# Recurrent attention and two MLPs: first chunks of all four batches first, head steps placed one by one

**Profiler page.** How to read it: one execution, slowest core, us unless ns; L and a number is a source line. 1 busy time by engine, 2 the same in 40 slices (tenths; PEclk the granted TensorE clock), 3 DMA queues, 4 the chain that set the end, 5 groups by cost and what they waited for, 6 DMA issues and landing times.

```text
span 1068.0 us, 18083 instructions
## 1 busy us (share of the span) xinstructions
PE 1024.9 (96%) x6966; PEld 917.3 (86%) x6966; DVE 681.1 (64%) x1326; ACT 583.1 (55%) x1095; POOL 2.8 (0%) x17
## 2 busy tenths in 40 slices
PE   1789999999999999999999999999999999999997
PEld 1678999998888888888888899999999999999996
DVE  5889988887777777777653366645445454454443
ACT  7879888776677666766452255423333233232322
POOL 1000000000000000000000000000000000000000
PEclk9979999999999999999999999999999999999999
DMA  6555433223223222421010053101001010010000
GB/s 114 123 119 111 77 68 54 45 61 52 38 38 67 38 38 43 84 39 23 1 38 1 1 178 127 45 1 60 1 19 41 1 60 1 14 47 1 30 1 33
DMA packets 176044, 51.57 MB, mean 48 GB/s; under 512 B 151504, under 2 KB 172112, under 8 KB 175952
## 3 DMA queue, kind: packets, MB, share of 16 engines
q1 hardware_dynamic: 175808, 50.15, 21.9%
q10 hardware_dynamic: 144, 0.20, 0.1%
HBM read 40.89 MB, written 9.44 MB: 47 GB/s over the span
## 4 chain that ended last, share of the span: by engine, by line
PE 90%; DVE 5%; ACT 3%; issue 1%; POOL 0%; POOLq 0%; DVEq 0%; ACTq 0%
PE ph L747 37%; PE acc L765 32%; PE even L765 5%; PE odd L855 3%; PE even L823 2%; PE odd L823 2%; PE even L815 2%; PE odd L815 2%; PE even L834 1%; PE chain L775 1%; PE even L843 1%; PE chain L799 1%; PE even L847 1%; PE even L838 1%; PE chain L789 1%
## 5 line engine op out<-in xcount | busy, mean ns | idle before, releaser
L747 PE MATMUL ph<-x_hi,w_hi 128*128 128x512 f32 (+2 forms) x624 | 239.1, 383 | 0.8 <-DVE x_lo L639 0.8
L503 DVE TENSOR_TENSOR g_lo<-gf,g_hi 128x512 fp32r<-128x512 f32 (+2 forms) x208 | 134.8, 648 | 164.4 <-ACT g_hi L319 164.3
L747 PE MATMUL ph<-x_hi,w_lo 128*128 128x512 f32 (+2 forms) x624 | 235.3, 377 | 0.0
L747 PE MATMUL ph<-x_lo,w_hi 128*128 128x512 f32 (+2 forms) x624 | 234.6, 376 | 0.0
L319 ACT CAST g_hi<-gf 128x512 fp32r<-128x512 f32 (+2 forms) x208 | 122.0, 586 | 171.4 <-PE even L765 128.4
L311 ACT ACTIVATE gx<-ph 128x512 f32<-128x512 f32 (+2 forms) x208 | 117.4, 564 | 140.9 <-PE ph L747 140.8
L747 PEld LDWEIGHTS ph<-x_hi,w_hi 128*128 128x128 f32 x624 | 117.4, 188 | 20.4 <-issue 5.6
L747 PEld LDWEIGHTS ph<-x_hi,w_lo 128*128 128x128 f32 x624 | 117.2, 188 | 19.6
L747 PEld LDWEIGHTS ph<-x_lo,w_hi 128*128 128x128 f32 x624 | 117.3, 188 | 15.5
L765 PE MATMUL acc<-g_hi,w_hi 128*128 128x512 f32 (+2 forms) x336 | 126.0, 375 | 0.6 <-DVE g_lo L503 0.6
L765 PE MATMUL acc<-g_hi,w_lo 128*128 128x512 f32 (+2 forms) x336 | 121.1, 360 | 0.0
(11 more groups left out here) (130 smaller groups left out, 1565.9 us busy)
## 6 DMA issues: line engine op xcount, KB each, us to landing
wraw<-in_moe_w_out SPq DMA_DIRECT2D x32, 192.0 KB
gate<-in_a_re SPq DMA_DIRECT2D x24, 192.0 KB, 3.1
gate<-in_a_im SPq DMA_DIRECT2D x24, 192.0 KB, 3.5
qk<-in_q SPq DMA_DIRECT2D x24, 192.0 KB, 3.0
qk<-in_k SPq DMA_DIRECT2D x24, 192.0 KB, 3.9
rot<-hidden SPq DMA_DIRECT2D x6, 768.0 KB, 6.0
out<-res SPq DMA_DIRECT2D x5, 768.0 KB, 4.3
vs<-in_v SPq DMA_DIRECT2D x24, 128.0 KB, 4.1
```

The costliest lines, as they stand in the source:

```text
L503: vec.tensor_tensor(gs[1][:, n % 2, 0:size], gf[:, n % 2, 0:size], gs[0][:, n % 2, 0:size].bitcast(F32), ALU.subtract).then_inc(g_lo, 1)
L747: ins = mm(ph[n % 2][:, 0:size], ws[hi][:, j, 0, kc * P:(kc + 1) * P], xs[lo][:, T % 2, kc, 0:size], start=i == 0, stop=i == KC * len(PART ...
```

**Old kernel.**

- median time, 3 runs: 1069.86 us (1066.51 to 1070.89)
- the profiled execution's own time: 1069.76 us
- its span: 1068.0 us
- mean granted TensorE clock: 0.991
- TensorE (PE) busy: 1024.9 us, 96%
- VectorE (DVE) busy: 681.1 us, 64%
- ScalarE (ACT) busy: 583.1 us, 55%
- TensorE waits, all releasers, the longest: 10.9 us, once, for VectorE
- from 80 to 120 us: PE, DVE, ACT busy: 37.66, 38.94, 35.95 us
- from 900 to 1000 us: PE, DVE, ACT busy: 100.00, 45.52, 31.65 us

**Reference program.**

```python
B, H, S, D = 4, 8, 768, 48          # q, k, v, a_re, a_im: (B, H, S, D)
mag = sqrt(a_re**2 + a_im**2)
scale = minimum(mag, 0.999) / (mag + 1e-6)
a_re_n, a_im_n = a_re * scale, a_im * scale
for t in range(S):
    S_re, S_im = ar * S_re - ai * S_im + outer(k_t, v_t), ar * S_im + ai * S_re
    y[:, :, t] = einsum('bhd,bhde->bhe', q_t, S_re)
x = y.transpose(0, 2, 1, 3).reshape(B * S, H * D)     # 3072 x 384
h = x @ moe_w_in;  x = maximum(0.01 * h, h) @ moe_w_out        # 384 -> 2048 -> 384
h = x @ moe2_w_in; out = elu(h) @ moe2_w_out                   # 384 -> 2048 -> 384
```

**Change tried.**

- Chunks are numbered position first: chunk m is position m // 4 of batch m % 4. So chunks 0 to 3 are the first chunks of the four batches, and each batch has a state of its own (`state[:, m % B]`). A first chunk has no state to read; its sum times its end decay is written straight into the state.
- The phase of a first chunk comes from one matmul with the triangular matrix `causal` and stays in rows = tokens; its end phase for the next chunk comes from matmuls with the last column of the identity. The two transposes and the scan are left out there.
- Chunk 1 works in buffers and banks that the MLP doesn't use yet (`res`, `gx`, `gf`, `acc`, `ph`), so that it waits for nothing of chunk 0.
- The steps of the first eight chunks and of the first 16 weight loads have places given one by one, in 64ths of a slot and for each engine by itself; the others follow at 256 units a chunk. The order of steps within a slot is another too.
- The gain goes in place over the squares, the end decay's two matmuls move from `decay_back` to `phase_back`, and `magd` is copied in a step of its own (`ends_out`).
- In the end ScalarE copies blocks 0 and 2 and VectorE 1 and 3; all three stores are issued by SyncE, where ScalarE issued the last one itself.

The core of the diff (comparable edits, `m` by `used(m)` in waits and buffers by `..._of(m)`, are cut):

```diff
-    HEAD, WLAG, XSTEP, WS, TB = 20, 3, 4, 2, TOK // P
+    FIRST, START, PACE, LEAD = -100090, 822, 64, 8
+    WLAG, XSTEP, WS, TB = 3, 4, 2, TOK // P
     CHUNKS = (2, 3, 4, 4, 4, 4, 3)
-    W0_SLOTS = (8, 9, 11, 13, 15, 16, 17, 18, 19, 21, 22, 23, 24, 26, 27, 30)
     assert sum(CHUNKS) == M and S % P == 0 and KC * P == E and N % TOK == 0
...
-    SLOTS = HEAD + ITEMS + 1
+    SLOTS = range(FIRST, PACE * ITEMS + 1)
+    JUDGE = START + 4 * PACE * (M - LEAD - 1) + 17 * PACE
...
-    def chunk_at(a, offset):
-        m, r = divmod(a - offset, 4)
-        return m if r == 0 and 0 <= m < M else None
+    def chunks_at(a, offset, lead=()):
+        m, r = divmod(a - START - offset, 4 * PACE)
+        return [c for c, x in enumerate(lead) if x == a] + ([m + LEAD] if r == 0 and 0 <= m < M - LEAD else [])
 
     def item_at(a, ahead):
-        n = a - HEAD + ahead
-        return n if 0 <= n < ITEMS else None
+        n, r = divmod(a + ahead, PACE)
+        return n if r == 0 and 0 <= n < ITEMS else None
 
     def first(m):
-        return m % CH == 0
+        return m < B
 
     def end(m):
-        return m % CH == CH - 1
+        return m >= M - B
 
     def sums_before(m):
-        return m - m // CH
+        return min(m, M - B)
+
+    def used(m):
+        return 0 if m < 2 else 1 if m == 2 else m
...
+        def mag_bank(m):
+            return acc[1] if m == 1 else chain
+
+        def ang_bank(m):
+            return acc[2 * m] if m < 2 else chain
+
+        def sum_bank(m):
+            return acc[2 * m] if m < 2 else odd
+
+        def halves(m):
+            return ph if m == 1 else (even, odd)
...
+        def weights_at(a, ahead, lead):
+            j, r = divmod(a + ahead - PACE * ((T1 - 1) * FC + WLAG), PACE)
+            return [i for i, x in enumerate(lead) if x == a] + ([FC + j] if r == 0 and 0 <= j < FC else [])
...
             def store_last():
-                tok = tiles[-1][1]
-                sp.wait_ge(last_act, 1)
-                sp.dma_start(out[tok:tok + P, :], res[:, 0:E]).then_inc(stored, 16)
-                sp.wait_ge(last_dve, 2)
-                sp.dma_start(out[tok + P:tok + 3 * P, :].rearrange("(b p) d -> p b d", p=P),
-                             res[:, E:3 * E].rearrange("p (b d) -> p b d", d=E)).then_inc(stored, 16)
-
-            load_gates(0)
-            load_gates(1)
-            load_qk(0)
-            load_v(0)
-            for a in range(SLOTS):
-                if (m := chunk_at(a, 3)) is not None and m >= 1:
+                for copied, count, b, n in ((last_act, 1, 0, 1), (last_act, 2, 1, 2), (last_dve, 2, 3, 1)):
+                    sp.wait_ge(copied, count)
+                    if n == 2:
+                        sp.wait_ge(last_dve, 1)
+                    sp.dma_start(rows_of(CH - 1)[:, b:b + n],
+                                 res[:, b * E:(b + n) * E].rearrange("p (b d) -> p b d", d=E)).then_inc(stored, 16)
+
+            for a in SLOTS:
+                for m in chunks_at(a, -136, (19, 45, 57, 71, 100, 154, 201, 326)):
                     load_qk(m)
-                if (n := weight_at(a + 1)) is not None:
+                for m in chunks_at(a, -586, (-128, -49, 37, 55, 58, 73, 102, 181)):
+                    load_gates(m)
+                for n in weights_at(a, PACE, (-13, 22, 55, 56, 58, 70, 81, 93, 114, 141, 148, 170, 197, 221, 237, 237)):
                     load_weights(n)
...
-                act.wait_ge(f_used, ITEMS)
-                sc.copy(res[:, 3 * E:4 * E], accs[3][:, 0:E]).then_inc(last_act, 1)
-                tok = tiles[-1][1] + 3 * P
-                act.wait_ge(last_act, 2)
-                act.dma_start(out[tok:tok + P, :], res[:, 3 * E:4 * E]).then_inc(stored, 16)
+                act.wait_ge(last_made, 3)
+                sc.copy(res[:, 2 * E:3 * E], accs[2][:, 0:E]).then_inc(last_act, 1)
...
-                for m in (1, 2):
-                    dve.wait_ge(last_made, m + 1)
-                    vec.tensor_copy(res[:, m * E:(m + 1) * E], accs[m][:, 0:E]).then_inc(last_dve, 1)
+                dve.wait_ge(last_made, 2)
+                vec.tensor_copy(res[:, E:2 * E], accs[1][:, 0:E]).then_inc(last_dve, 1)
+                dve.wait_ge(f_used, ITEMS)
+                vec.tensor_copy(res[:, 3 * E:4 * E], accs[3][:, 0:E]).then_inc(last_dve, 1)
...
             def phases(m):
+                x, y = phase[:], turn_of(m)
                 dve.wait_ge(angle_t, m + 1)
-                if m:
-                    dve.wait_ge(phase_ready, m)
-                for p in range(KC):
-                    ins = vec.tensor_tensor_scan(phase[:, p], chain[:, p * P:(p + 1) * P], ones[:],
-                                                 0.0 if first(m) else turn[:, p, P - 1:P], ALU.add, ALU.mult)
-                ins.then_inc(scan_ready, 1)
-                dve.wait_ge(scan_ready, m + 1)
-                if m:
-                    dve.wait_ge(phase_t, m)
-                step(vec.tensor_scalar(turn[:], phase[:], 1.0 / TURN, ROUND, ALU.mult, ALU.add))
-                step(vec.tensor_scalar(turn[:], turn[:], ROUND, -TURN, ALU.subtract, ALU.mult))
-                vec.tensor_tensor(turn[:], phase[:], turn[:], ALU.add).then_inc(phase_ready, 1)
+                if first(m):
+                    x = split(ang_bank(m)[:, 0:E], KC)
+                else:
+                    if m > B:
+                        dve.wait_ge(phase_ready, m)
+                        vec.tensor_copy(carry[:, (m - 1) % B], turn[:, :, P - 1:P]).then_inc(carried, 1)
+                    if m < 2 * B:
+                        dve.wait_ge(carried_first, m - B + 1)
+                    else:
+                        dve.wait_ge(carried, m - 2 * B + 1)
+                    for p in range(KC):
+                        ins = vec.tensor_tensor_scan(x[:, p], ang_bank(m)[:, p * P:(p + 1) * P], ones[:],
+                                                     carry[:, m % B, p], ALU.add, ALU.mult)
+                    ins.then_inc(scan_ready, 1)
+                    dve.wait_ge(scan_ready, m - B + 1)
+                if used(m):
+                    dve.wait_ge(phase_t, used(m))
+                if 0 < used(m) <= B:
+                    dve.wait_ge(sine_ready, used(m))
+                step(vec.tensor_scalar(y, x, 1.0 / TURN, ROUND, ALU.mult, ALU.add))
+                step(vec.tensor_scalar(y, y, ROUND, -TURN, ALU.subtract, ALU.mult))
+                vec.tensor_tensor(y, x, y, ALU.add).then_inc(phase_ready, 1)
...
+            def ends_out(m):
+                if first(m):
+                    dve.wait_ge(phase_t, m + 1)
+                    vec.tensor_copy(carry[:, m], ang_bank(m)[:, E + H:E + H + KC].unsqueeze(2)).then_inc(carried_first, 1)
+                else:
+                    dve.wait_ge(sine_ready, m + 1)
+                vec.tensor_copy(magd[:, m % 2], ang_bank(m)[0:D2, E:E + H].rearrange("d (r p) -> d r p", r=2)) \
                     .then_inc(magd_ready, 1)
-                step(vec.tensor_tensor(qk[:, m % 2], qk[:, m % 2], sines[:].unsqueeze(1).broadcast_to([P, 2, E]), ALU.mult))
...
             def sum_state(m):
-                dve.wait_ge(state_made, sums_before(m) + 1)
+                new = split(sum_bank(m)[0:D2, :], H)
+                dve.wait_ge(state_made, m + 1)
                 if first(m):
-                    vec.tensor_copy(stsum[:].rearrange("d h e -> d (h e)"), odd[0:D2, :]).then_inc(sum_ready, 1)
+                    dve.wait_ge(magd_ready, m + 1)
+                    vec.tensor_tensor(by_pair(state[:, m]), by_pair(new), decayed(m), ALU.mult).then_inc(sum_ready, 1)
                 else:
-                    vec.tensor_tensor(stsum[:].rearrange("d h e -> d (h e)"), odd[0:D2, :],
-                                      state[:].rearrange("d h e -> d (h e)"), ALU.add).then_inc(sum_ready, 1)
+                    if m > B:
+                        dve.wait_ge(state_ready, m - B)
+                    if m < 2 * B:
+                        dve.wait_ge(sum_ready, m)
+                    vec.tensor_tensor(stsum, new, state[:, m % B], ALU.add).then_inc(sum_ready, 1)
 
             def next_state(m):
-                dve.wait_ge(sum_ready, sums_before(m) + 1)
+                dve.wait_ge(sum_ready, m + 1)
                 dve.wait_ge(y_made, m + 1)
-                vec.tensor_tensor(by_pair(state[:]), by_pair(stsum[:]), decayed(m), ALU.mult).then_inc(state_ready, 1)
...
             def angles_across(m):
                 pe.wait_ge(angle_ready, m + 1)
-                pe.wait_ge(decay_ready, m + 1)
+                if m >= 2:
+                    pe.wait_ge(decay_ready, m + 1)
+                if first(m):
+                    mm(ang_bank(m)[:, 0:E], causal[:], ang_of(m), start=True, stop=True).then_inc(angle_t, 1)
+                    return
                 for p in range(KC):
-                    ins = tr(chain[:, p * P:(p + 1) * P], ang[:, p * P:(p + 1) * P], ident[:])
+                    ins = tr(ang_bank(m)[:, p * P:(p + 1) * P], ang_of(m)[:, p * P:(p + 1) * P], ident[:])
```

(129 more changed lines are left out.)

330 lines of the change are left out of this document (164 added, 166 removed).

**Effect.** The kernel now needs 1.6% less time.

The changed kernel takes 1051.78 us (median of 4 runs, 1051.52 to 1052.07) against 1069.91 us: 18.1 us less, ratio 0.9836, 95% interval 0.9814 to 0.9858.

The account below looks back on a forecast made before the run. TensorE was taken to bound the kernel from about 80 us, with the change acting ahead of that. Idle time 8 us, VectorE's head 4 and the clock 2 made 14 us: 1056 us, 1045 to 1067 8 times in 10.

Parts of the forecast that it names:

- the freed dependencies: Head, before 80 us: the second chunk no longer needs the first one's state and phase or shares its buffers; both ready near 50 us.
- strongest way to the slower side: Head and each tile's start: steps placed one by one stall in-order engines, 8 us lost, 1078 us; chance of slower 0.09.
- The layers begin about 18 us earlier: End of the head: first layer's first matmul, at 69.72 us before, comes about 18 us sooner, though not all is gained.
- 8 us from idle time: TensorE, mostly before 50 us, where some 28 of its 43.1 us idle time lie: 8 us gained.
- 2 us from the clock: TensorE between 50 and 80 us, granted clock 0.56 and 0.79, 23.9 us busy worth about 17: 2 us gained.
- The steady order stays, so nothing there: Steady part of the layers: one up product, then the down two items back, stays as it was; no gain given.
- The last stores: 0.3 us either way: End of the kernel: the changed last stores are worth 0.3 us, faster or slower.
- VectorE's lighter head, 4 us: Head on VectorE: rid of four chunks' phase scans, 4 us gained; it is busy 38.94 of 40 us from 80 to 120 us.

**Why the prediction was right, and where its reasons were not.**

The forecast was 1056 us, 14 us faster; measured were 1051.78 us, 18.1 us faster, inside the range of 1045 to 1067.

**The main cause, as the runs show it: the places of the steps, given one by one for each engine.** With the order of chunks, the buffers of chunk 1, the triangular matmul and the new stores all kept, and the steps alone put back to the old slots, the kernel took 1068.78 us, ratio 0.9994 to the kernel before. Up to the first item ScalarE has 99 instructions in all three kernels; it is idle 17.8 us there before, 15.6 us with the old slots and everything else new, and 7.9 us in the changed kernel. The 9.9 us less idle time go with 12.05 us by which the first item comes earlier. That the places act through this idle time is read from the traces, not tested by itself. Almost half of their worth comes later: with the steps alone put back the kernel is 9.5 us behind the changed one at the first item and 17.1 us at the end. And the gain needs more than the places: with transposes and a scan in place of the triangular matmul, under the new places, it was gone as well (1069.96 us).

**The prediction gave the gain to the freed dependencies** (chunks 0 and 1 no longer wait for each other). That step failed as a cause. Freed and left at the old places, they bring no measurable time (1068.78 us): in these traces engines take their steps in the order of their list, and a step that is ready behind one that waits does not run. Chunk 1's own buffers, taken away at the old places, cost 2.6 us. The new order of steps was made with them; that it needs them was not tried. The short path of the phase it does need, in part at least: the chain with transposes instead of the triangular matmul took 1069.96 us under the new places and 1063.23 us with two steps of it moved, where a set of places made for the longer path might do better. So the freed dependencies don't give the gain alone; whether the places would, on the old dependencies, was not tried. The Trainium skill (PSUM — Partial Sum Buffer, Engine vs sequencer instructions) says that the queues of ScalarE and VectorE are strictly first in, first out, and that matmuls start in program order; with transposes and a scan put back, three transposes that were 0.85 us of work stood on TensorE behind a step of another chunk that waited 11.72 us, and ScalarE waited 5.72 us for the next such set; that agrees.

**The prediction named the places as its strongest way to the slower side**: steps that stall engines working in order, 8 us lost. The mechanism is real, only it struck the experiments and not the change: one copy of 0.15 us put a slot late cost 14.4 us of waits, and the kernel 15.3 us.

**Its sum came out near partly by luck.** By TensorE, which ends the kernel, the 17.7 us between the two spans are 7.7 us less idle time and 10.0 us less busy time: 6.4 us up to the first item, 4.5 from there to item 92, less 0.9 up to the second layer. The prediction had 8 us for idle time, 2 for the clock and 4 for VectorE. So the idle term fits, the 4 us for VectorE have nothing in this account that answers to them, and 8 us of busy time were not foreseen. The terms one by one:

**"The layers begin about 18 us earlier"**: 13.0 us (56.7 against 69.7 us for the first matmul). Both first chunks were thought ready near 50 us; the remainder just ahead of the first matmul starts at 56.06 us.

**"8 us from idle time"**: TensorE's idle time ahead of its tail fell by 6.2 us (43.1 - 6.7 before, 35.4 - 5.2 after). Near enough.

**"2 us from the clock"** was too small. For the same count of 264 matmuls up to the first item TensorE was busy 39.52 us before and 33.16 us after. Before, the lower level of 1.2 GHz lay on 52 to 68 us, where TensorE was busy 13.4 of 16 us; after, the clock read 0.50 from 23.8 to 37.4 us only. The prediction named a low clock from 50 us on only; durations show that TensorE was slow ahead of it too (four transposes of one kind took 1.06 us there and 0.61 us later). By them 241 of the 264 matmuls were at half speed before and 57 after. So some 6 us of TensorE's busy time went with the clock; what of the 12 us at the first item is due to it stays open. One piece can be priced: the last steps of the second chunk's output, on the chain of waits just ahead of the first item, took 6.3 us at the low clock and 3.4 us for a later chunk at full clock, 2.9 us. No run held the clock fixed, so how the places' worth divides between order and clock is not known. The clock's part is not a safe gain: with the same head and the old stores, two of four runs took 1056 us and two 1052, and the trace of one of the longer ones has a further slow stretch from 62.5 to 69.2 us. The Trainium skill (TensorE: Matmul & The Clock Gate, Part 1) says that the gate has two levels only, and the stretches of 24 to 36 us after and 52 to 68 us before, at exactly 0.50, agree. It says too that the number of matmuls at the lower level at a kernel's start differs between runs of one kernel. The first slow stretch of the two traces of the same head differs little, 57 matmuls up to 37.4 us and 61 up to 38.5 us; what sets them apart here is the second stretch.

**"The steady order stays, so nothing there"**: from the first item to the second layer's first, 587.29 us before and 583.20 after, 4.1 us. From 145 us on no wait of TensorE is recorded in either trace up to item 92. TensorE's busy time fell at nearly the same count: from item 0 to item 92 it has 4324 and 4326 matmuls in 515.0 and 510.5 us. Most of it is in the first matmul of each `down` product of the first layer, 375 ns in the mean before and 366 after over 336 of them, 3.1 us. It goes with the order of steps in a slot: with the steps alone put back these matmuls took 126.0 us in all as before (126.0), and 122.9 to 123.3 us in the kernels with the new places (changed kernel 122.9). So the prediction's "nothing there" failed by some 3 us. Why the order does this was not tested; it may be short waits that the modelled ends hide.

**"The last stores: 0.3 us either way"** was too small. The tail went from 12.95 to 11.39 us, 1.56 us, and was 12.4 us with the old shares put back alone, so 1.0 us is shown to be theirs.

**"VectorE's lighter head, 4 us"**: VectorE has 101 instead of 110 instructions up to the first item and 4.3 us less busy time. No run isolates this term. ScalarE had less idle time than VectorE there (7.9 against 12.5 us), so VectorE's load is not likely to have set the head's end.

**What to carry to other kernels.**

When engines work from fixed lists, taking a dependency away may pay only once the lists are made anew for it (here nothing of 18 us before that): look, per engine, for idle time whose releaser is a step of another tile while ready work stands behind it. Count the instructions of the engine that is busiest up to the first useful matmul; if that count does not change, most of the room to win is its idle time there, here 17.8 us of 71. And compare two kernels at equal items, not at equal times: a lead of 21.7 us at item 28 held 147 matmuls put off, and 16.1 us were left. Read TensorE's speed from the duration of one step that recurs, and not from the granted clock alone.

**What was new about the hardware.**

- The granted clock reads 1.00 at the start of a trace though TensorE runs at half speed. Four transposes of one kind took 1.06 us at 12 us (read as 1.00), 1.09 at 29 us (0.50) and 0.60 at 50 us (1.00) in the changed kernel; in the kernel before they took 1.06 us up to 42 us, with the clock read as 1.00 all along, and 0.61 at 83 us.
- One program ran in two pairs of times 4 us apart, 1052.34 and 1051.97 against 1056.31 and 1055.77 us. The trace of 1056.31 us has a second slow stretch in its head, from 62.5 to 69.2 us, which the changed kernel with the same head and 1052.07 us has not, and the lag grows from 0.76 to 3.45 us across it. The other three runs were not traced.
- The triangular matmul (128x384, one start, float32) runs as two instructions, overlapped. The pair took 1.65, 1.49 and 1.65 us for the first three chunks, at half speed, and 0.88 us for the fourth, at full speed. Three transposes of 128x128 took 0.87 us at half speed and 0.49 to 0.55 us at full speed, so at equal speed the pair takes TensorE about as long as two sets of transposes, one there and one back, with no scan on VectorE between them.
